# Loading q, k and a of the next unit in the middle of a unit: a change to when SyncE issues its loads

## The chip, the cores and the metric
One Trainium2 chip, of which the kernel uses one core. The metric is the device time of an execution in microseconds (us), with the data in the chip's memory before and after.

## The reference
Three stages follow each other. The first is a linear attention with a complex decay, over 4 batches, 8 heads, 768 steps and a head width of 48:

```python
mag = np.sqrt(a_re * a_re + a_im * a_im)
scale = np.minimum(mag, 0.999) / (mag + 1e-06)
a_re_n, a_im_n = (a_re * scale, a_im * scale)
for t in range(S):
    new_re = ar * S_re - ai * S_im
    new_im = ar * S_im + ai * S_re
    kv = np.einsum('bhd,bhe->bhde', k[:, :, t], v[:, :, t])
    S_re, S_im = (new_re + kv, new_im)
    y[:, :, t] = np.einsum('bhd,bhde->bhe', q[:, :, t], S_re)
```

Its y, reshaped to 3072 tokens of 384, goes through a feed-forward layer of width 2048 whose activation is a rational function, and that through eight dense experts of width 1024, weighted by a softmax that is balanced over rows and columns eight times. All is float32.

## The kernel before
All work is written out, instruction by instruction, in one program without loops at run time. Attention is done in eight **units** (NU), each half the heads of one batch element. A unit has two parts.

*Preparing* (`natural(u)`): a, in a layout with 24 consecutive steps in a partition, is normalised: squares on ScalarE, and what follows on VectorE and ScalarE in turn. The product that carries the name **decay** is the magnitude of a for the whole unit (tile M2, shown as M). Then the **rotation**, the running product of the unit complex numbers, is built: within groups of six steps in place, and over groups into PG; the last of these VectorE products has the name **group_products**. TensorE turns the products of whole segments (L374), ScalarE copies them out, and GpSimd scans over the segments (L818, tiles X and W). TensorE turns the result back (L387), VectorE copies it (SPX) and resumes: it spreads the product over the groups and multiplies q and k by it, half a unit at a time; the last of these is **k_turned**(u, 1). TensorE turns the products into the layout for matmuls (L364), and ScalarE copies them to KQ.

*The unit itself* (`unit(u)`, `tail(u)`): the triangle of each chunk of 128 steps is built from blocks of rising size. TensorE makes the blocks (L413 for the small ones, each instruction 96x32 by 96x32; L426 for the large ones), and between sizes VectorE multiplies k and q by decays. States of chunks follow (L442, L452), and y (L467, L469). VectorE's last step of y is **y_low**(u, 3).

The preparing of unit u + 1 and the tail of unit u - 1 are woven between the 16 steps of unit u, by tables of step numbers for each engine (PREPARE_AT, END_AT). In VectorE's table for u + 1, decay comes at step 4 of unit u, the group products at step 5, the last rotation at step 8; y_low(u - 1, 3) comes at step 10. Each engine runs its list in order and waits on counters of the others; `V.at(name)` is the count of VectorE's work at which the named step is done.

SyncE issues all transfers and does nothing else, in order too. For each unit these are: `load_a`, two transfers, into `entry` for even units and `a_odd` for odd ones; `load_qk`, two transfers, into a part of `entry` and into K, one place for all units; `load_v`; and `move_y`, four transfers that write y to memory, high and low parts apart. `load_x(0)`, in the loop's fifth turn, reads the first tile of the feed-forward layer's input back. `load_piece` reads a piece of its weights.

The transfers of a have to wait until the rotation of the unit before last has been used, those of q and k until the unit before has.

Of the kernel before, what the change touches and what calls it, by code (L numbers as in the profile page):

```python
# [16 lines left out]
NU = 2 * B  # L17
# [95 lines left out]
def build(nc, io, tables=None):  # L113
    ctx = ExitStack()
    pe, ve, ac, po, sp = nc.tensor, nc.vector, nc.scalar, nc.gpsimd, nc.sync
    counts = {}

    def count(name, step=1):
        c = Count(ctx.enter_context(nc.semaphore(name)), step, tables[name] if tables else None)
        counts[name] = c  # L120
        return c

    T, V, A, G = count("tensor_done"), count("vector_done"), count("scalar_done"), count("gpsimd_done")
# [47 lines left out]
    def load_piece(j):  # L171
        q, kind = divmod(j, 2)
        L = L_piece[j % 2]
        if kind == 0:
            sp.dma_start(piece_place[0].rearrange("p (k f) -> p k f", k=KD),
                         io["moe_w_in"].rearrange("(k p) f -> p k f", p=P)[:, :, q * FQ:(q + 1) * FQ]).then_inc(L.sem, L.tick("piece", j))
        else:
            sp.dma_start(piece_place[1].rearrange("p (f d) -> p f d", d=D),
                         io["moe_w_out"].rearrange("(f p) d -> p f d", p=P)[:, q * RQ:(q + 1) * RQ, :]).then_inc(L.sem, L.tick("piece", j))
# [17 lines left out]
    def load_x(n):  # L197

        sp.wait_ge(L_x.sem, L_x.at("x", ((n + 1) * TT - 1) // S * 2 + 1))
        for i in range(2):  # L200
            sp.dma_start(x_tile(n)[:, i, :, :].bitcast(F32), x_store[i].rearrange("(k p) t -> p k t", p=P)[:, :, n * TT:(n + 1) * TT]).then_inc(
                L_tile[n].sem, L_tile[n].tick("x tile", n))
# [24 lines left out]
    with ExitStack() as st:  # L227
# [49 lines left out]
        def rotation(u):  # L277

            return (a_odd[:, :] if u % 2 else entry[:, 0:2 * NAT]).rearrange("p (c n) -> p c n", c=2)
# [583 lines left out]
        def sync_attention():  # L863
            def load_natural(u, L, pairs, name):
                b, h0 = divmod(u, 2)
                for dst, key in pairs:
                    sp.dma_start(dst, io[key][b, h0 * HU:(h0 + 1) * HU].rearrange("h (g t) d -> (h g) (t d)", t=SEG)).then_inc(L.sem, L.tick(name, u))

            def load_a(u):
                load_natural(u, L_a[u % 2], ((rotation(u)[:, 0, :], "a_re"), (rotation(u)[:, 1, :], "a_im")), "a")  # L870

            def load_qk(u):
                load_natural(u, L_qk, ((Q, "q"), (K[:, :], "k")), "q and k")

            def load_v(u):
                b, h0 = divmod(u, 2)
                sp.dma_start(Vs[:, :, :], io["v"][b, h0 * HU:(h0 + 1) * HU].rearrange("h (c s) e -> s (h c) e", s=CH)).then_inc(L_v.sem, L_v.tick("v", u))

            def move_y(u):
                b, hh = divmod(u, 2)  # L880
                for src, dst in ((yh, x_store[0]), (yl, x_store[1])):
                    for r in range(2):
                        rows = dst[hh * DU:(hh + 1) * DU, b * S:(b + 1) * S].rearrange("(g r e) t -> r e g t", r=2, e=HD)[r]
                        sp.dma_start(rows, src[r * 64:r * 64 + HD, :, :].bitcast(F32)).then_inc(L_x.sem, L_x.tick("x", u))

            load_qk(0)
            load_v(0)
            load_a(1)
            sp.wait_ge(V.sem, V.at("k_turned", 0, 1))
            load_a(2)  # L890
            load_qk(1)
            for u in range(NU):
                if u == NU - 1:
                    for j in range(2):
                        sp.wait_ge(V.sem, V.at("split", j))
                        load_piece(j + 2)
                if u:
                    sp.wait_ge(V.sem, V.at("y_low", u - 1, 3))
                    move_y(u - 1)
                    load_v(u)  # L900
                if u == 4:
                    load_x(0)
                    sp.dma_start(Wg[:, :, :], io["moe2_w_gate"].rearrange("(k p) e -> p k e", p=P)).then_inc(L_wg.sem, L_wg.tick("w_gate"))
                if u + 1 < NU:
                    sp.wait_ge(V.sem, V.at("k_turned", u + 1, 1))
                if u + 3 < NU:
                    load_a(u + 3)
                if u + 2 < NU:
                    load_qk(u + 2)
                elif u + 2 == NU:  # L910
                    load_piece(0)
                    load_piece(1)
            for j in range(2, 2 * EARLY_Q):
                sp.wait_ge(V.sem, V.at("split", j))
                load_piece(j + 2)
            sp.wait_ge(V.sem, V.at("y_low", NU - 1, 3))
            move_y(NU - 1)
# [4 lines left out]
        scalar_end = scalar_attention()  # L922
        gpsimd_attention()
        sync_attention()


# [458 lines left out]
```

## Time and profile before
| | us |
|---|---|
| median of 3 runs | 2763.32 |
| lowest and highest | 2762.49, 2766.8 |
| the profiled execution, its own time | 2771.15 |
| its span | 2769.9 |
| mean granted TensorE clock, of full speed | 0.914 |

The profile is of one execution. A row of the order of time has the start, the time taken, engine, source line, operation, output<-inputs, shapes, and how many equal instructions were merged; in square brackets stands how long the engine had been idle before it, and what ended that. "issue" there means that the engine waited for nothing that the profile shows. L490, L493 and L496 are VectorE's helpers for products, fused operations and copies, L681 ScalarE's for copies, L818 GpSimd's for products, so that tiles tell the steps apart.

### The profile page before, as it was taken

The page shows a single profiled execution, that of the slowest core. Times are in us where ns is not written, and L with a number is a line of the kernel's source. Part 1 is how long each engine was busy: PE and PEld are TensorE (multiplying, and loading weights), DVE is VectorE, ACT ScalarE, POOL GpSimd, SP SyncE. Part 2 cuts the span into 40 slices and gives each one's busy share as a digit, 9 for nine tenths or more (in the row PEclk, how much of TensorE's full clock was granted, in tenths as well). Part 3 has the DMA queues.
Part 4 walks back from the last instruction along what each step waited for, and adds up shares of the span by engine and source line. Part 5 has one row for each costly group of instructions (what it writes and reads, how often), then busy time and mean ns, then how long its engine had stood idle before and what let it go on. Part 6 is the DMA issues. An engine that isn't in the chain of part 4 may idle for free.

```text
span 2769.9 us, 50060 instructions
## 1 busy us (share of the span) xinstructions
PE 2436.5 (88%) x22031; PEld 2158.7 (78%) x22031; DVE 1533.8 (55%) x2238; ACT 924.2 (33%) x1493; POOL 476.7 (17%) x429
## 2 busy tenths in 40 slices
PE   2366666666799999999999999999999999999999
PEld 1355555555678888689999999998999999999898
DVE  5788788888698888662344333333333333333332
ACT  3244333443498999721111111112111111111211
POOL 2333423243056666400000000000000000000000
PEclk8666766577799999999999999999999999999999
DMA  2012201211250000100000000000000000000001
GB/s 74 24 37 62 62 21 43 85 46 45 56 177 1 1 1 1 46 24 1 24 23 16 8 24 23 1 24 23 1 23 24 1 23 23 23 1 24 1 12 57
DMA packets 62280, 82.03 MB, mean 30 GB/s; under 512 B 27504, under 2 KB 44144, under 8 KB 62064
## 3 DMA queue, kind: packets, MB, share of 16 engines
q1 hardware_dynamic: 62064, 78.83, 8.8%
q8 instruction: 174, 2.85, 0.4%
q14 instruction: 42, 0.34, 0.0%
HBM read 64.67 MB, written 14.16 MB: 28 GB/s over the span
## 4 chain that ended last, share of the span: by engine, by line
PE 76%; DVE 13%; issue 4%; POOL 4%; ACT 2%; DMA 0%; SPq 0%; DVEq 0%; ACTq 0%; POOLq 0%
PE bank L955 24%; PE bank L957 23%; PE bank L956 23%; DVE W L490 5%; POOL W L818 2%; DVE KQ L490 2%; PE bank L413 1%; POOL X L818 1%; PE bank L426 1%; DVE QK L490 1%; DVE a_odd L490 1%; DVE entry L490 1%; PE bank L364 1%; PE bank L442 1%; DVE states L490 1%
## 5 line engine op out<-in xcount | busy, mean ns | idle before, releaser
L1326 ACT ACTIVATE Hh<-bank 128x512 fp32r<-128x512 f32 x384 | 229.7, 598 | 1307.8 <-PE bank L957 1307.8
L1274 DVE SCALAR_TENSOR_TENSOR Hl<-bank,Hh 128x512 fp32r<-128x512 f32 x384 | 265.5, 692 | 519.8 <-ACT Hh L1326 519.4
L955 PE MATMUL bank<-W2h,Hh 128*128 128x384 f32 x1536 | 514.3, 335 | 0.0
L957 PE MATMUL bank<-W2h,Hl 128*128 128x384 f32 x1536 | 514.1, 335 | 0.0
L956 PE MATMUL bank<-W2l,Hh 128*128 128x384 f32 x1536 | 513.6, 334 | 0.0
L1290 DVE SCALAR_TENSOR_TENSOR acc<-bank,Pw,acc 128x384 f32<-128x384 f32 x336 | 207.6, 618 | 412.8 <-PE bank L957 411.9
L957 PE MATMUL bank<-x_rest,W1l 128*128 128x512 f32 x960 | 374.8, 390 | 0.0
L956 PE MATMUL bank<-x_rest,W1h 128*128 128x512 f32 x960 | 374.6, 390 | 0.0
L955 PE MATMUL bank<-x_rest,W1h 128*128 128x512 f32 x960 | 373.8, 389 | 0.0
L955 PEld LDWEIGHTS bank<-W2h,Hh 128*128 128x128 f32 x1536 | 288.4, 188 | 3.1
L956 PEld LDWEIGHTS bank<-W2l,Hh 128*128 128x128 f32 x1536 | 288.3, 188 | 3.1
L957 PEld LDWEIGHTS bank<-W2h,Hl 128*128 128x128 f32 x1536 | 288.2, 188 | 0.0
L957 PEld LDWEIGHTS bank<-x_rest,W1l 128*128 128x128 f32 x960 | 180.2, 188 | 37.7
L956 PEld LDWEIGHTS bank<-x_rest,W1h 128*128 128x128 f32 x960 | 180.2, 188 | 36.3
L955 PEld LDWEIGHTS bank<-x_rest,W1h 128*128 128x128 f32 x960 | 180.3, 188 | 36.0
L413 PE MATMUL bank<-KQ 96*32 96x32 f32 x9216 | 123.8, 221 | 64.7 <-issue 52.9
L413 PEld LDWEIGHTS bank<-KQ 96*32 96x32 f32 x9216 | 112.3, 134 | 78.4 <-issue 61.1
L1089 POOL TENSOR_TENSOR uq<-uq,ab 128x512 f32<-128x512 f32 x96 | 124.4, 1296 | 159.3 <-ACT uq L1060 107.8
L490 DVE TENSOR_TENSOR KQ<-KQ,TOT 96x1536 f32<-96x1536 f32 x66 | 116.2, 1774 | 35.0 <-PE bank L413 27.1
L1095 POOL TENSOR_TENSOR gl<-p,gh 128x512 fp32r<-128x512 f32 x96 | 124.4, 1296 | 53.2 <-ACT gh L1080 53.2
L955 PE MATMUL bank<-gh,Wo_h 128*128 128x512 f32 x288 | 113.4, 394 | 7.3 <-POOL gl L1095 4.0
L957 PE MATMUL bank<-gh,Wo_l 128*128 128x512 f32 x288 | 112.8, 392 | 0.0
(171 smaller groups left out, 3713.2 us busy)
## 6 DMA issues: line engine op xcount, KB each, us to landing
entry<-in_moe_w SPq DMA_DIRECT2D x32, 768.0 KB, 5.6
x_rest<-x_store SPq DMA_DIRECT2D x10, 768.0 KB, 12.3
entry<-in_q SPq DMA_DIRECT2D x8, 576.0 KB, 6.6
K<-in_k SPq DMA_DIRECT2D x8, 576.0 KB, 7.8
Vs<-in_v SPq DMA_DIRECT2D x8, 576.0 KB, 6.4
x_store<-yh SPq DMA_DIRECT2D x16, 288.0 KB, 3.5
x_store<-yl SPq DMA_DIRECT2D x16, 288.0 KB, 4.6
out<-acc SPq DMA_DIRECT2D x6, 768.0 KB, 3.5
```

The source lines that it names most:

```text
L364: ins = pe.matmul(out[0:HD2, t * P:(t + 1) * P], SOURCE[name][:, 4 * i + t, :, :].rearrange("p c d -> p (c d)"), ident[:, :], is_transpose ...
L413: ins = pe.matmul(out[j * SUB:(j + 1) * SUB, n * SUB:(n + 1) * SUB], kt[:, s0:s0 + SUB], qt[:, s0:s0 + SUB], start=True, stop=True, tile_p ...
L490: ve.tensor_tensor(out, a, b, op).then_inc(V.sem, V.tick(*name))
L818: po.tensor_tensor(out, a, b, op).then_inc(G.sem, G.tick(*name))
L955: pe.matmul(out, ah, bh, start=first, stop=False)
L956: pe.matmul(out, ah, bl, start=False, stop=False)
L957: return pe.matmul(out, al, bh, start=False, stop=last)
L1089: po.tensor_tensor(uq_b[:, f % 2, :], uq_b[:, f % 2, :], ab_b[:, f % 2, :], ALU.mult).then_inc(G.sem, G.tick("q", f))
L1095: po.tensor_tensor(gl_b[:, f % 2, :], p_b[:, f % RING, :], gh_b[:, f % 2, :].bitcast(F32), ALU.subtract).then_inc(G.sem, G.tick("g_low", f))
L1274: ve.scalar_tensor_tensor(out=Hl[hb][:, f, :], in0=bank[f][:, :], scalar=0.0, in1=Hh[hb][:, f, :].bitcast(F32), op0=ALU.max, op1=ALU.subtr ...
L1290: ve.scalar_tensor_tensor(out=row, in0=down_bank(u, n, t)[:, 0:D], scalar=Pw[:, n * PT + t, e:e + 1], in1=row, op0=ALU.mult, op1=ALU.add). ...
L1326: ac.activation(Hh[hb][:, f, :], bank[f][:, :], ACT.Relu).then_inc(A.sem, A.tick("hidden_high", u, n, f))
```

## The change
Before, SyncE issued the loads of a for unit u + 3 and of q and k for unit u + 2 together, behind y and v of the turn. After, it issues q and k of unit u + 1 when decay(u + 1) is done, and a of unit u + 2 when group_products(u + 1) are done, ahead of its wait for y. The loads ahead of the loop lose those of a(2) and q, k(1). The wait for the last rotation is left only ahead of the first two weight pieces.

```diff
             load_qk(0)
             load_v(0)
             load_a(1)
-            sp.wait_ge(V.sem, V.at("k_turned", 0, 1))
-            load_a(2)
-            load_qk(1)
             for u in range(NU):
                 if u == NU - 1:
                     for j in range(2):
                         sp.wait_ge(V.sem, V.at("split", j))
                         load_piece(j + 2)
+                else:
+                    sp.wait_ge(V.sem, V.at("decay", u + 1))
+                    load_qk(u + 1)
+                if u + 2 < NU:
+                    sp.wait_ge(V.sem, V.at("group_products", u + 1))
+                    load_a(u + 2)
                 if u:
                     sp.wait_ge(V.sem, V.at("y_low", u - 1, 3))
                     move_y(u - 1)
...
-                if u + 1 < NU:
+                if u + 2 == NU:
                     sp.wait_ge(V.sem, V.at("k_turned", u + 1, 1))
-                if u + 3 < NU:
-                    load_a(u + 3)
-                if u + 2 < NU:
-                    load_qk(u + 2)
-                elif u + 2 == NU:
                     load_piece(0)
                     load_piece(1)
```

## Rows read from the trace of the kernel before
**Rows 1.** The page: busy time, DMA queues (packets, MB), the chain's engines, and one issue.

```profile
PE 2436.5 (88%) x22031; PEld 2158.7 (78%) x22031; DVE 1533.8 (55%) x2238; ACT 924.2 (33%) x1493; POOL 476.7 (17%) x429
...
q8 instruction: 174, 2.85, 0.4%
...
PE 76%; DVE 13%; issue 4%; POOL 4%; ACT 2%; DMA 0%; SPq 0%; DVEq 0%; ACTq 0%; POOLq 0%
...
K<-in_k SPq DMA_DIRECT2D x8, 576.0 KB, 7.8
```

**Rows 2.** SyncE's issues in order of time: y leaves for memory.

```profile
234.25 1.73 SPq L884 DMA_DIRECT2D x_store<-yh  x2
...
494.40 0.80 SPq L884 DMA_DIRECT2D x_store<-yh  x2
...
585.85 2.22 SPq L884 DMA_DIRECT2D x_store<-yh  x2
...
670.31 1.33 SPq L884 DMA_DIRECT2D x_store<-yh  x2
```

**Rows 3.** Windows: width, busy time by engine, granted clock, share of DMA engines, GB/s.

```profile
141.00:153.00 12.00, 7.46 (x218) 5.98 (x217) 7.78 (x6) 8.41 (x16) 0.00 (x0) 0.78 0.55 199
234.00:251.00 17.00, 11.60 (x449) 10.78 (x442) 10.78 (x10) 10.62 (x17) 5.82 (x2) 0.73 0.88 247
...
494.00:515.00 21.00, 12.32 (x539) 11.75 (x539) 12.65 (x11) 11.29 (x18) 5.56 (x2) 0.66 0.87 272
585.00:602.00 17.00, 10.66 (x544) 9.99 (x535) 12.44 (x12) 10.96 (x18) 6.97 (x3) 0.84 0.68 177
...
371.00:383.00 12.00, 7.99 (x234) 6.47 (x234) 8.54 (x13) 4.52 (x9) 9.73 (x13) 0.78 0.01 3
```

**Rows 4.** TensorE in order of time: runs that begin behind a stop called issue.

```profile
75.47 1.94 PE L413 MATMUL bank<-KQ 96*32 96x32 f32 x128 [3.99 <-issue]
...
128.73 0.91 PE L413 MATMUL bank<-KQ 96*32 96x32 f32 x50 [1.65 <-issue]
...
151.05 6.03 PE L426 MATMUL bank<-KQ 96*32 96x32 f32 x85 [3.38 <-issue]
...
248.93 1.97 PE L413 MATMUL bank<-KQ 96*32 96x32 f32 x127 [3.71 <-issue]
...
511.93 2.02 PE L413 MATMUL bank<-KQ 96*32 96x32 f32 x127 [5.64 <-issue]
...
597.71 1.22 PE L413 MATMUL bank<-KQ 96*32 96x32 f32 x116 [2.20 <-issue]
```

**Rows 5.** VectorE in order of time, the waits behind three of these stops.

```profile
76.41 0.96 DVE L490 TENSOR_TENSOR KQ<-KQ,MT 96x768 f32<-96x768 f32 x1 [1.48 <-PE bank L413]
...
152.31 1.75 DVE L490 TENSOR_TENSOR KQ<-KQ,TOT 96x1536 f32<-96x1536 f32 x1 [3.40 <-PE bank L426]
...
249.51 0.96 DVE L490 TENSOR_TENSOR KQ<-KQ,MT 96x768 f32<-96x768 f32 x1 [2.37 <-PE bank L413]
```

**Rows 6.** VectorE in unit 3: decay (M), the scan's result (SPX), first use of q.

```profile
355.27 1.36 DVE L493 SCALAR_TENSOR_TENSOR M<-W 128x1152 f32<-128x1152 f32 x1
...
387.44 0.26 DVE L496 COPY SPX<-bank 128x96 f32<-128x96 f32 x1 [3.96 <-PE bank L387]
...
393.72 1.36 DVE L490 TENSOR_TENSOR QK<-entry 128x1152 f32<-128x1152 f32 x1
```

**Rows 7.** TensorE in unit 3: the segments' transposes and a stop behind them.

```profile
371.66 0.59 PE L374 MATMUL bank<-ident,PG 128*48 128x128 f32 x2 [5.70 <-DVE PG L490]
...
379.49 0.75 PE L413 MATMUL bank<-KQ 96*32 96x32 f32 x64 [0.36 <-issue]
```

**Rows 8.** ScalarE at the end of unit 3: its first reading of a.

```profile
410.41 1.25 ACT L678 ACTIVATE W<-a_odd,small 128x1152 f32<-128x1152 f32 x1
```

**Rows 9.** GpSimd in order of time: scaling of k and q, two products merged.

```profile
155.11 5.57 POOL L818 TENSOR_TENSOR KQ<-KQ,TOT 96x1536 f32<-96x1536 f32 x2 [30.67 <-PE bank L426]
...
326.81 7.25 POOL L818 TENSOR_TENSOR KQ<-KQ,TOT 96x1536 f32<-96x1536 f32 x2 [26.23 <-PE bank L426]
```

## The prediction
> **What bounds the kernel now.** I read the page first. TensorE is busy 88% of the span and holds 76% of the chain that ended last, but that is mostly the two feed-forward stages [rows 1]. The edit is confined to SyncE's list in the attention stage, the first 730 us or so. What it is worth is decided by what ends last there, and whatever that stage gives up is handed on whole, because the stages behind it are one row of TensorE work that simply starts earlier.
>
> Then I read SyncE's issues in order of time, to get the period of a unit [rows 2]. The first y leaves at 234.25, the fourth at 494.40, so three periods average (494.40 - 234.25) / 3 = 86.72 us. The next is 585.85 - 494.40 = 91.45, the one after 670.31 - 585.85 = 84.46. TensorE, VectorE, ScalarE and GpSimd do the same work in each of them. What differs is what SyncE sends at their start. The view by windows shows how much [rows 3]: in the three ordinary ones 17 us at 247 GB/s, 4.20 MB; in the long one, where the first tile of x is loaded too, 21 us at 272 GB/s, 5.7 MB; in the short one, where no a is left to load, 17 us at 177 GB/s, 3.0 MB. More bytes at the boundary, longer unit: that is the observation on which I build.
>
> The third view, TensorE's own order of time, says through what [rows 4]. TensorE stops in the middle of runs of L413, matmuls of 15 ns that wait for nothing: "issue" 3.71 us at 248.93, 3.99 at 75.47, 3.38 at 151.05, 5.64 at 511.93 in the unit with most bytes, 2.20 at 597.71 in the one with fewest. It runs out of instructions: the page has 174 instruction packets of 2.85 MB on a DMA queue of their own, 16.4 KB each, which over the 2 x 22031 instructions of TensorE is 65 bytes for one, so that a packet holds about 128 matmuls with their weight loads [rows 1]; and the pieces behind a stop are x127 and x128. VectorE then waits for the block that TensorE hasn't made: 2.37 us at 249.51, 1.48 at 76.41, 3.40 at 152.31 [rows 5]. So at unit boundaries the path runs through TensorE's instruction supply, and data transfers lie beside it in the same 16 DMA engines, 87 to 88% busy in the two fullest bursts [rows 3].
>
> **The change part by part.** Nothing is added or dropped on any engine but SyncE: all loads stay, and the increments on which SyncE now waits exist already. q and k are two transfers of 576 KB [rows 1], 1.18 MB, and a is as much, so 2.36 MB leave an ordinary boundary. 4.2 MB become 1.8.
>
> *Is the data there in time?* In unit 3, decay ends at 356.6 (355.27 + 1.36), and q and k are first read at 393.72 [rows 6]: 37 us for a transfer that lands in 7.8 [rows 1]. a would leave at about 371.6, when TensorE takes up the last group product [rows 7], and ScalarE reads the same kind of load at 410.41 [rows 8]: 39 us. In unit 0, before y exists, the distances are of the same size. Cost 0, and if a transfer took twice as long still 0.
>
> *What stands behind the new waits on SyncE?* The moving of y and the load of v. They wait for the last part of y, which comes at the end of a unit; group products come in its middle. Cost 0. The pieces of the first weights still wait for the last rotation. Cost 0.
>
> *What the boundary gives back.* The price of 1.18 MB is read from two periods: 86.72 - 84.46 = 2.26 us. The load of x prices 1.5 MB at 91.45 - 86.72 = 4.73.
> Units 2 to 4 lose 2.36 MB. The first half is worth 2.26. The second lies between nothing (the supply may already keep up) and 2.26 again. I take 0.5, nearer nothing, since a stop of 1.65 us, at 128.73, occurs with nothing else moving [rows 4]. 3 x 2.76 = 8.3; bounds 6.8 and 13.6.
> Unit 5 falls from 5.7 to 3.3 MB, between the short unit and the ordinary: 84.46 + 2.26 x 0.3 / 1.18 = 85.0, so 6.4; bounds 4.7 (down to 86.72) and 9.2 (down to 84.46 - 2.26).
> Unit 6 loses q and k alone, the uncertain second half: 0.8; bounds 0 and 2.3.
> Unit 1 starts with a burst of a, q and k only, 199 GB/s over 12 us [rows 3]. Its stop of 3.38 held VectorE for 3.40 [rows 5]. I take 2.0; bounds 0 and 3.4.
> Unit 0 has the stop of 3.99, but VectorE waited 1.48 for it [rows 5]. I take 1.3; bounds 0 and 1.5.
> Unit 7 had no such loads: 0.
> Sum 8.3 + 6.4 + 0.8 + 2.0 + 1.3 = 18.8; bounds 11.5 and 30.
>
> *What the middle of a unit takes on.* The q and k transfers now run while VectorE is busy with group products, and TensorE before long waits 5.70 us for it [rows 7]. A late block of instructions falls into that wait: 0. The a transfers run beside the scan on GpSimd. TensorE runs dry there for 0.36 us at 379.49 already, between two parts of L413 [rows 7]; with a burst this could become the 3.99 of unit 0. But VectorE, which would be late by it, idles 3.96 us just behind, until the scan is done [rows 6]. So I take 0. If the stop were the 5.64 of unit 5, (5.64 - 0.36) - 3.96 = 1.3 us a unit would show, 8 over six units. Transfers in the middle have the queue to themselves: 3 GB/s now [rows 3].
>
> Against the profiled execution: 2771.15 - 18.8 = 2752.4. The median of the runs shown is 7.8 us lower, 2763.3, and there I forecast 2744.5.
>
> **The rivals.**
> *The supply isn't slowed by data; no change.* The stops might be TensorE's own rate of fetching, and the periods differ for other reasons: the granted clock is 0.73 over the ordinary boundary shown and 0.84 in the short one [rows 3], which alone could make 2 us. For it: the stop of 1.65 us at 128.73 has no burst beside it [rows 4]. Against it: the longest stop is in the largest burst, and the long unit's 5 us lie where TensorE and VectorE both stand still, which no clock explains. It gives 2763. "Runtime: NRT & Kernel Launch" of the Trainium skill, section "Instruction fetch mechanics", states this rule: instructions arrive in 16 KiB blocks on a queue of the sequencer's own, and the fetch is hidden since dispatch is slower than the fill. By it the sum would be 0; the 16.4 KB packets agree with it, the stops of 2.2 to 5.6 us do not.
>
> *The gain is real but VectorE takes most of it.* With TensorE on time, VectorE's own chain of rotations is next, and phases shift so that its operations meet GpSimd's more often. Then only half of the low bound appears, about 6 us: 2757.
>
> *The scan on GpSimd is stretched; slower.* The scan is on the path: 15.8 us from TensorE's segment transposes at 371.66 to the 387.44 at which VectorE resumes [rows 6, 7]. The a transfers would write beside it. For it: two GpSimd products of 96x1536 took 5.57 us at 155.11, after the burst, and 7.25 at 326.81 inside one, 30% more [rows 9]. Against it: those two pairs are far larger than the scan's products, and VectorE worked beside them at different moments. If 30% held for all of it, 4.7 us in each of six units, 28 in all, less 18.8: 2772.9. It decides from 18.8 / 6 = 3.1 us a unit. At 199 GB/s 1.18 MB last 6 us, which makes 1.8 us a unit and 11 in all the nearer price: still faster, 2755.5.
>
> **How the numbers follow.** Chances: the forecast (gain of 11.5 to 30) 0.64, the partial gain (5.5 to 11.5) 0.07, no change 0.18, slower 0.11. What a measurement of this kernel can tell from no change is 0.2%, 5.5 us. So faster 0.71, same 0.18, slower 0.11. The predicted time is that of the likeliest, 2744.5; its own range is 2733 to 2752. The range for 8 in 10 leaves out the last of the high gains and reaches up to no change: 2735 to 2762.
>
> **What would show it.** In the profile after, y leaves in periods of about 84 us in units 2 to 4 and 85 in unit 5; the windows at those boundaries hold 1.8 MB; the stop near 3.7 us in L413 is 1.5 or less, and VectorE's 2.37 behind it below 1. The a and q, k transfers stand alone in the middle of a unit, no ScalarE or VectorE instruction waits for them, and from the segment transposes to VectorE's resuming it is still 15.8 us. I would be wrong if the stops keep their lengths in a quiet boundary, if they move to just before the scan and hold up TensorE's two segment transposes, or if the scan grows by over 3 us.

## The result and the profile after

| | before | changed |
|---|---|---|
| median of 8 runs, us | 2768.85 (2762.49 to 2771.19) | 2756.42 (2753.88 to 2759.77) |
| ratio, 95% interval | | 0.996 (0.9949 to 0.9971) |
| span of the profiled execution, us | 2769.9 | 2755.6 |

The changed kernel is 0.4% faster, 11 us by the ratio (8 to 14), 14.3 in the two profiles. The profiled execution of before, with 2771.15, lies at the upper end of its eight, so differences of profiles come out larger than the ratio. I had forecast 18.8, with 11.5 as the low bound: the direction came true, the size didn't. The time lies inside the range of 2735 to 2762. The three runs that I had of the kernel before stood low among the eight, which moves my absolute number a further 5 us from the measured one.

SyncE's issues of the changed kernel, in order of time, answer to [rows 2], with one unit's q, k and a between two y:

```profile
230.48 2.22 SPq L884 DMA_DIRECT2D x_store<-yh  x2
...
315.84 1.55 SPq L884 DMA_DIRECT2D x_store<-yh  x2
...
349.45 0.35 SPq L867 DMA_DIRECT2D entry<-in_q  x1
349.85 0.43 SPq L867 DMA_DIRECT2D K<-in_k  x1
364.33 0.33 SPq L867 DMA_DIRECT2D a_odd<-in_a_re  x1
364.70 0.43 SPq L867 DMA_DIRECT2D a_odd<-in_a_im  x1
...
400.80 1.71 SPq L884 DMA_DIRECT2D x_store<-yh  x2
...
485.19 1.58 SPq L884 DMA_DIRECT2D x_store<-yh  x2
...
569.50 2.07 SPq L884 DMA_DIRECT2D x_store<-yh  x2
...
655.34 0.80 SPq L884 DMA_DIRECT2D x_store<-yh  x2
```

The periods of units 2 to 6 are 85.36, 84.96, 84.39, 84.31 and 85.84, where they were 87.51, 86.26, 86.38, 91.45 and 84.46. All long ones have come down to about 85, and the one that was already there has not.

The windows of the changed kernel (columns as in [rows 3]) at the boundaries, and last the middle of unit 3:

```profile
230.00:247.00 17.00, 12.32 (x536) 11.50 (x526) 12.94 (x12) 10.73 (x18) 6.03 (x3) 0.64 0.49 108
315.00:332.00 17.00, 11.75 (x537) 10.80 (x523) 13.08 (x11) 11.09 (x18) 5.96 (x2) 0.75 0.46 108
400.00:417.00 17.00, 11.02 (x592) 10.00 (x580) 13.85 (x12) 10.80 (x18) 7.96 (x3) 0.86 0.49 109
...
569.00:586.00 17.00, 13.29 (x540) 12.62 (x540) 12.28 (x11) 11.30 (x18) 5.55 (x2) 0.60 0.48 108
...
364.00:376.00 12.00, 8.27 (x234) 6.63 (x234) 8.45 (x12) 4.72 (x9) 9.94 (x13) 0.78 0.27 101
```

17 us at 108 GB/s are 1.84 MB in place of 4.20 [rows 3], as worked out. The column ahead of the share of the DMA engines is the granted clock. Read it against the periods: 0.64 with 85.36, 0.75 with 84.96, 0.86 with 84.39, 0.60 with 85.84. What is left of the differences goes with the clock: the lower it was, the longer the unit.

TensorE and VectorE of the changed kernel at the boundary that answers to [rows 4] at 248.93 and [rows 5] at 249.51:

```profile
236.32 2.79 PE L426 MATMUL bank<-KQ 96*64 96x64 f32 x24 [0.20 <-ACT AT L681]
239.04 2.56 PE L413 MATMUL bank<-KQ 96*32 96x32 f32 x170
243.04 1.97 PE L413 MATMUL bank<-KQ 96*32 96x32 f32 x127 [1.45 <-issue]
246.47 1.40 PE L413 MATMUL bank<-KQ 96*32 96x32 f32 x87 [1.45 <-issue]
```

```profile
240.68 2.32 DVE L490 TENSOR_TENSOR KQ<-KQ,MT 96x768 f32<-96x768 f32 x1 [3.83 <-ACT W L678]
242.93 0.58 DVE L607 COPY_PREDICATED blk<-masks,bank 128x384 f32<-128x384 int32 x1
243.63 0.96 DVE L490 TENSOR_TENSOR KQ<-KQ,MT 96x768 f32<-96x768 f32 x1
```

The stop of 3.71 is 1.45, and VectorE's 2.37 behind it is gone altogether. VectorE's wait of 3.83 ahead of that isn't one for the supply: while it lasts TensorE works through its last large blocks (L426) and the first small ones without a stop. This is a boundary at a low granted clock. At the one at 400.80, where the clock was 0.86, a stop of 2.05 us is left, and VectorE waits 1.08 behind it; so not every boundary reached the 1.5 and the 1 that I had named as signs.

Unit 3's middle, the rows that answer to [rows 6] and [rows 7]:

```profile
364.45 0.59 PE L374 MATMUL bank<-ident,PG 128*48 128x128 f32 x2 [5.70 <-DVE PG L490]
...
372.75 0.75 PE L413 MATMUL bank<-KQ 96*32 96x32 f32 x64 [0.71 <-issue]
```

```profile
348.07 1.36 DVE L493 SCALAR_TENSOR_TENSOR M<-W 128x1152 f32<-128x1152 f32 x1
...
380.23 0.26 DVE L496 COPY SPX<-bank 128x96 f32<-128x96 f32 x1 [3.96 <-PE bank L387]
...
386.50 1.36 DVE L490 TENSOR_TENSOR QK<-entry 128x1152 f32<-128x1152 f32 x1
```

From the transposes to VectorE's resuming it is 380.23 - 364.45 = 15.8 us, as before, though 1.2 MB now arrive beside the scan. The stop there has grown from 0.36 to 0.71, and VectorE still idles 3.96 behind it. q and k are issued at 349.45, 37 us ahead of their first use.

### The profile page after: what moved, and what is told of

Same layout as the page of the kernel before. It is cut to its first block, busy times and chain, and to the rows that moved or that the text cites. A ratio compares the mean times of both kernels' runs of the same rounds, so it can differ in the third digit from the quotient of the medians.

```text
span 2755.6 us, 50060 instructions
## 1 busy us (share of the span) xinstructions
PE 2439.3 (89%) x22031; PEld 2161.0 (78%) x22031; DVE 1532.8 (56%) x2238; ACT 924.0 (34%) x1493; POOL 485.2 (18%) x429
## 4 chain that ended last, share of the span: by engine, by line
PE 76%; DVE 13%; POOL 4%; issue 3%; ACT 3%; DMA 0%; SPq 0%; DVEq 0%; ACTq 0%; POOLq 0%
PE bank L953 24%; PE bank L955 24%; PE bank L954 24%; DVE W L490 5%; POOL W L818 2%; DVE KQ L490 2%; POOL X L818 1%; DVE QK L490 1%; PE bank L364 1%; PE bank L413 1%; PE bank L426 1%; DVE entry L490 1%; DVE a_odd L490 1%; ACT W L678 1%; DVE blk L607 1%
```

## The experiments

Each was timed 5 to 12 times, beside 11 to 24 executions of the kernel before on the same chip. The last column is the mean period of units 2 to 6 in the profile of each, (last y - first y) / 5; for the kernel before it is (670.31 - 234.25) / 5 = 87.21, for the changed one (655.34 - 230.48) / 5 = 84.97.

| run | median, us | ratio to before (95%) | mean period, us |
|---|---|---|---|
| e1, the changed kernel again | 2758.26 | 0.9964 (0.995 to 0.9977) | 85.31 |
| e2, q and k alone moved | 2760.63 | 0.9969 (0.9958 to 0.9981) | 86.18 |
| e3, a alone moved | 2760.74 | 0.9974 (0.9964 to 0.9984) | 85.34 |
| e4, moved loads cut | 2759.12 | 0.9961 (0.9947 to 0.9975) | 85.39 |
| e5, extra bytes at the boundary | 2766.4 | 0.9998 (0.9988 to 1.0008) | 87.36 |
| e6, extra bytes in the middle | 2756.68 | 0.9963 (0.995 to 0.9976) | 84.84 |
| e7, x tile in the middle as well | 2756.11 | 0.9954 (0.9939 to 0.997) | 84.53 |
| e8, and y in two halves | 2757.34 | 0.9959 (0.9946 to 0.9973) | 85.25 |
| e9, the changed kernel a third time | 2758.28 | 0.9958 (0.9944 to 0.9972) | 85.57 |
| e10, e7 again | 2756.44 | 0.9959 (0.9947 to 0.9971) | 85.62 |
| e11, nothing at the boundary | 2754.36 | 0.9952 (0.994 to 0.9965) | 84.82 |

e1 to e4 ran together, so did e5 to e8, and e9 to e11.

**e1.** No edit. 

> The changed kernel, once more, on the chip of the three runs that follow. Theory: each ordinary boundary gains only VectorE's waits behind TensorE's stops (some 2 us a unit), the unit with the load of x 7 us, and where TensorE's large blocks fall on the lower granted clock 1 to 2 us are given back. So 10 to 14 us faster than before, ratio 0.995 to 0.996. Rival: the gain of 14 us in the first profile was chance; then within 5 us of before.

It came out 10 us faster than before, the low end of what I expected. The unit with the x tile took 87.9 us here, not the 84.3 of the first profile, so it gave 3.5 us and not the 7 expected.

**e2.** The loads of q and k move, those of a don't:

```diff
             load_a(2)
-            load_qk(1)
...
+                else:
+                    sp.wait_ge(V.sem, V.at("decay", u + 1))
+                    load_qk(u + 1)
...
                 if u + 3 < NU:
                     load_a(u + 3)
-                if u + 2 < NU:
-                    load_qk(u + 2)
```

> Only q and k are loaded in the middle of the unit, a stays at its end: 1.18 MB less at a boundary. Theory (what counts is VectorE's wait behind a stop, and the first 1.18 MB taken away shorten the stops most): 7 to 10 us faster than before, over half of the whole change. Rival (linear in the bytes at the boundary): half of it, 5 to 6 us. Rival (transfers in the middle cost something beside group products): less than a alone gives.

**e3.** The reverse:

```diff
             sp.wait_ge(V.sem, V.at("k_turned", 0, 1))
-            load_a(2)
             load_qk(1)
...
+                if u + 2 < NU:
+                    sp.wait_ge(V.sem, V.at("group_products", u + 1))
+                    load_a(u + 2)
...
-                if u + 3 < NU:
-                    load_a(u + 3)
```

> Only a is loaded in the middle, beside GpSimd's scan; q and k stay at the end. Theory (the middle costs nothing): as e2, 7 to 10 us faster. Rival (the scan is stretched by the transfers beside it): the time from the segment transposes to VectorE's resuming grows from 15.8 us by 1 to 3, and this run is slower than e2 by 5 us or more.

The ratios make 8.6 us for q and k, 7.2 for a and 10 for both. The medians of e2 and e3 are equal. Either half gives most of the whole, against the linear rival's half, though the intervals of e2 and e3 reach down to about that half as well (5.3 and 4.4 us); so I lean on e11 below for the floor. The scan isn't stretched: from the transposes to VectorE's resuming it is 15.5 to 15.8 us in each of units 2 to 7 of e3. And a alone isn't slower than q and k alone by 5 us: the ratios are 1.4 us apart.

**e4.** Every later load of q, k and a is cut to a sliver:

```diff
-                    sp.dma_start(dst, io[key][b, h0 * HU:(h0 + 1) * HU].rearrange("h (g t) d -> (h g) (t d)", t=SEG)).then_inc(L.sem, L.tick(name, u))
+                    src = io[key][b, h0 * HU:(h0 + 1) * HU].rearrange("h (g t) d -> (h g) (t d)", t=SEG)
+                    if u >= 2 or (u == 1 and name != "a"):
+                        dst, src = dst[:, 0:HD], src[:, 0:HD]
+                    sp.dma_start(dst, src).then_inc(L.sem, L.tick(name, u))
```

> The changed kernel with the loads of q and k from unit 1 on and of a from unit 2 on cut to the first step of 24 in each partition (most of q, k and a of later units is then what was there before, so the output is another). No large transfer is left in the middle. Theory (the middle costs nothing): the same as e1 within 3 us. Rival (the transfers in the middle take back part of the gain): 6 to 10 us faster than e1.

2759.12 against e1's 2758.26: nothing is to be had from the middle. Within what the intervals leave, some 4 us over all units, the transfers cost nothing there.

**e5.** Useless bytes in place of those that left:

```diff
                     load_v(u)
+                    if u < NU - 2:
+                        copy_extra(u)
...
+            def copy_extra(u):
+                b, h0 = divmod(u, 2)
+                for i, key in enumerate(("q", "k", "v", "a_re")):
+                    sp.dma_start(scratch[i], io[key][b, h0 * HU:(h0 + 1) * HU].rearrange("h (g t) d -> (h g) (t d)", t=SEG)).then_inc(
+                        L_extra.sem, L_extra.tick("extra"))
```

> The changed kernel with 2.36 MB of useless copies (memory to memory, never read) behind y and v at five unit boundaries, in place of the bytes that the change took away there. Theory (data in the DMA engines delays TensorE's instruction packets, whatever the data is): the stops of 2.5 to 5 us come back, the periods rise from 84.5 to 86 to 88 and with the x tile beyond 90, and the time is that of before or above it: 8 to 20 us over the changed kernel. Rival (it is the place in SBUF or the late issue of q, k and a that mattered): the changed kernel's time within 3 us.

It is the time of before, 0.9998, some 10 us over the changed kernel. The data touched no engine's tiles: the copies go from memory to memory. TensorE and VectorE of e5 at the boundary of unit 2:

```profile
247.69 1.97 PE L413 MATMUL bank<-KQ 96*32 96x32 f32 x127 [5.36 <-issue]
```

```profile
248.28 0.96 DVE L490 TENSOR_TENSOR KQ<-KQ,MT 96x768 f32<-96x768 f32 x1 [4.04 <-PE bank L413]
```

The stop is back, 5.36 in place of 1.45 (it was 3.71 before), with VectorE's wait behind it. That settles the cause: bytes that are under way when TensorE runs through its 15 ns matmuls. Two numbers missed: the periods are 90.40, 86.08, 87.30, 86.05 and 86.96, so the first is over 88, and the unit with the x tile took 86.05 us, not over 90. The x tile was issued behind the copies, at 505.44, when most of the short matmuls may have been past. That this is why it cost nothing is argued, not shown: at one and the same place it cost nothing in two profiles of the changed kernel, and 3.5 us in the third.

**e6.** The same call of copy_extra stands behind `load_a(u + 2)`, for u of 1 to 5.

> The same 2.36 MB of useless copies, five times, but behind the load of a in the middle of the unit, beside GpSimd's scan. Theory (TensorE's and VectorE's waits of some 4 us there cover a late packet): within 3 us of the changed kernel. Rival (the middle is covered only just, and the scan or the blocks beside it get longer): 5 to 20 us over it, and 15.8 us from the segment transposes to VectorE's resuming grow.

Two rows of TensorE and two of VectorE, in unit 3 of e6:

```profile
363.42 0.60 PE L374 MATMUL bank<-ident,PG 128*48 128x128 f32 x2 [5.70 <-DVE PG L490]
...
374.46 1.08 PE L413 MATMUL bank<-KQ 96*32 96x32 f32 x64 [3.42 <-issue]
```

```profile
375.60 1.96 DVE L490 TENSOR_TENSOR KQ<-KQ,TOT 96x1536 f32<-96x1536 f32 x1 [2.55 <-PE bank L413]
379.07 0.26 DVE L496 COPY SPX<-bank 128x96 f32<-128x96 f32 x1 [1.01 <-PE bank L387]
```

This is how cover works. The stop of 0.71 has become 3.42, VectorE waits 2.55 for the block, and its next wait, for the scan, shrinks from 3.96 to 1.01. The scan itself ends on time: 379.07 - 363.42 = 15.65 us. It is the same kind of stop, of about the same size. At five boundaries the copies cost 10 us in all, and here nothing.

**e7 and e10.** The x tile is loaded in the middle too:

```diff
                     sp.wait_ge(V.sem, V.at("group_products", u + 1))
                     load_a(u + 2)
+                if u == 4:
+                    load_x(0)
+                    sp.dma_start(Wg[:, :, :], io["moe2_w_gate"].rearrange("(k p) e -> p k e", p=P)).then_inc(L_wg.sem, L_wg.tick("w_gate"))
```

(and the same three lines behind `load_v(u)` are taken out; one of them loads the gate's weights).

> The changed kernel with the load of the first x tile (1.57 MB) moved from the boundary behind y and v to the middle of a unit, behind a. Theory: the one period that is still long (84.3, 87.9 and 88.8 in three profiles) becomes 84.5; 2 to 4 us faster than the changed kernel. Rival (VectorE bounds that unit as well by now): same within 1 us.

> e7 again, beside the changed kernel. Theory: 1 to 4 us faster than e9, from the one unit at whose start the x tile is loaded. Rival: within 1 us.

e9, which they are compared with, is the changed kernel without an edit, expected 9 to 12 us faster than before; the ratio makes it 11.6. The unit in question took 84.37 and 84.20 us, as the theory had it, against 84.31, 87.93 and 84.35 in the three profiles of the changed kernel. In time the two can't be told apart: e10 is 1.8 us below e9, with ratios of 0.9959 and 0.9958.

**e8.** On top of e7, y leaves in two parts:

```diff
-                    sp.wait_ge(V.sem, V.at("y_low", u - 1, 3))
-                    move_y(u - 1)
+                    for g in range(HU // 2):
+                        sp.wait_ge(V.sem, V.at("y_low", u - 1, 2 * g + 1))
+                        move_y(u - 1, slice(g, g + 1))
```

> e7, and the y of a unit leaves in two halves, the first when its two parts are done, ahead of the last rotation. It takes 0.6 MB and half of the packets under 512 bytes from the boundary. Theory (VectorE's own work bounds the unit once the stops behind which it waits are gone; what is left of them is TensorE's rate of fetching): 0 to 3 us faster than e7. Rival (the remaining stops are due to y): 5 to 10 us faster than e7, periods of 82 to 83.

It gave nothing: 2757.34 against e7's 2756.11, and a mean period of 85.25, not the 82 to 83 of the rival.

**e11.** On top of e7, y and v are cut:

```diff
-                        sp.dma_start(rows, src[r * 64:r * 64 + HD, :, :].bitcast(F32)).then_inc(L_x.sem, L_x.tick("x", u))
+                        n = S if u >= NU - 2 else 8
+                        sp.dma_start(rows[:, :, 0:n], src[r * 64:r * 64 + HD, :, 0:n].bitcast(F32)).then_inc(L_x.sem, L_x.tick("x", u))
...
-                sp.dma_start(Vs[:, :, :], io["v"][b, h0 * HU:(h0 + 1) * HU].rearrange("h (c s) e -> s (h c) e", s=CH)).then_inc(L_v.sem, L_v.tick("v", u))
+                n = HC if u == 0 else 2
+                sp.dma_start(Vs[:, 0:n, :], io["v"][b, h0 * HU:(h0 + 1) * HU].rearrange("h (c s) e -> s (h c) e", s=CH)[:, 0:n, :]).then_inc(L_v.sem, L_v.tick("v", u))
```

> e7, and y and v are cut to a sliver as well at five boundaries (y of units 0 to 5 to 8 of 768 steps, v from unit 1 on to 2 of its 24 blocks; the rest of what is read later is filled from q and k in the middle of units, so the output is another). Nothing large is left at these boundaries. Theory (a floor of about 84.3 us: VectorE's work and the scan, and TensorE's own rate of fetching): periods of 83.5 to 84.5, at most 3 us faster than e10. Rival (every byte at the boundary costs, 2.3 us for 1.18 MB as I had priced it): periods of 81 to 82, 12 us faster than e10.

The windows at two boundaries of e11, and TensorE at the first:

```profile
231.00:248.00 17.00, 11.87 (x499) 11.01 (x501) 13.22 (x11) 10.61 (x17) 6.51 (x3) 0.72 0.05 8
316.00:333.00 17.00, 11.92 (x504) 10.97 (x495) 13.24 (x12) 10.62 (x17) 6.11 (x3) 0.73 0.05 8
```

```profile
243.57 1.33 PE L413 MATMUL bank<-KQ 96*32 96x32 f32 x118 [1.46 <-issue]
247.23 1.40 PE L413 MATMUL bank<-KQ 96*32 96x32 f32 x87 [1.73 <-issue]
...
582.45 1.36 PE L413 MATMUL bank<-KQ 96*32 96x32 f32 x116 [2.51 <-issue]
```

The last of these rows is from the boundary of the shortest unit, 84.30 us. VectorE there:

```profile
582.87 1.34 DVE L490 TENSOR_TENSOR KQ<-KQ,MT 96x768 f32<-96x768 f32 x1 [1.60 <-PE bank L413]
```

8 GB/s are left, and TensorE still stops for 1.46 and 1.73 us. The periods are 84.3 to 85.4, a little over my 83.5 to 84.5, and the mean of 84.82 is close to that of the changed kernel, 84.97 to 85.57. The median is 2.1 us below e10's, with intervals that overlap. So the last 1.8 MB of a boundary cost nothing that can be told here, and 12 us, as the rival had it, are excluded. (The copies that fill y's place, 1.2 MB a unit, run in the middle; e6 has more there and isn't slower.) There is a floor, and the change has come close to it. Part of it is TensorE's own supply: in the shortest unit, with next to no data under way, TensorE stops for 2.51 us and VectorE waits 1.60 behind it.

**The clock.** The windows at the boundaries of e9, whose periods alternate (86.45, 84.34, 86.38, 84.35, 86.34):

```profile
229.00:246.00 17.00, 13.15 (x537) 12.53 (x531) 11.71 (x10) 11.21 (x18) 5.58 (x2) 0.60 0.49 108
315.00:332.00 17.00, 10.53 (x609) 9.62 (x594) 13.49 (x12) 10.97 (x18) 7.92 (x3) 0.89 0.47 109
400.00:417.00 17.00, 12.97 (x526) 12.29 (x516) 11.79 (x10) 10.99 (x18) 5.56 (x2) 0.60 0.46 108
486.00:503.00 17.00, 9.17 (x509) 8.30 (x500) 13.10 (x12) 10.73 (x18) 8.15 (x3) 0.88 0.74 202
570.00:587.00 17.00, 13.64 (x541) 12.64 (x540) 11.77 (x11) 11.39 (x19) 5.55 (x2) 0.60 0.48 108
```

and the same work of TensorE in the first and in the second of them, 84 matmuls of the large blocks and 170 small ones:

```profile
232.78 6.49 PE L426 MATMUL bank<-KQ 96*32 96x32 f32 x84 [0.52 <-issue]
239.19 2.56 PE L413 MATMUL bank<-KQ 96*32 96x32 f32 x170
243.25 1.97 PE L413 MATMUL bank<-KQ 96*32 96x32 f32 x127 [1.50 <-issue]
...
318.33 2.48 PE L426 MATMUL bank<-KQ 96*32 96x32 f32 x60 [0.42 <-issue]
321.56 1.58 PE L426 MATMUL bank<-KQ 96*64 96x64 f32 x24 [0.74 <-ACT AT L681]
323.07 1.75 PE L413 MATMUL bank<-KQ 96*32 96x32 f32 x171
326.96 1.23 PE L413 MATMUL bank<-KQ 96*32 96x32 f32 x117 [2.15 <-issue]
```

with VectorE behind the last of these stops:

```profile
327.40 1.62 DVE L490 TENSOR_TENSOR KQ<-KQ,MT 96x768 f32<-96x768 f32 x1 [1.31 <-PE bank L413]
```

At 0.60 the large ones take 6.49 us, at 0.89 from 318.33 to 323.14, 4.8 with the wait inside. The small ones take 2.56 and 1.75. Together that is 2.5 us, and the periods (84.3 and 86.4) are 2.0 us apart, with equal bytes but for the x tile in the fourth. That is as much as the bytes do. No run sets the clock, so this rests on its own ups and downs.

All the profiles (but e8's, whose y leaves otherwise) can be sorted by both, with the granted clock over the 17 us behind the first issue of y. Periods in us of units 2 to 6; units with the x tile and those with a clock between 0.66 and 0.80 are left out:

| sent at the boundary | clock 0.81 to 0.90 | clock 0.58 to 0.65 |
|---|---|---|
| 4.2 MB (before, e5) | 86.1 to 87.0 (3 units) | 87.3 and 90.4 |
| 3.0 MB (before, e2, e3) | 84.0 to 84.8 (5), and one of 86.45 | 87.1 and 87.3 |
| 1.8 MB (changed, e1, e2, e4, e6, e7, e9, e10) | 84.1 to 85.1 (15) | 84.9 to 86.8 (9) |
| 0.1 MB (e11) | 84.3 and 84.5 | 85.1 |

At the higher clock the first 1.18 MB taken away give about 2 us, and what goes beyond them nothing. At the lower clock no such edge is seen, but there the units are few.

## Why the prediction came out as it did

**What bounds the kernel** held, and is shown. The short matmuls outrun the supply of instructions; e5 lengthens the stops with foreign bytes and brings back the time of before. Even at 8 GB/s stops of 1.5 us remain (e11). The Trainium skill's "Runtime: NRT & Kernel Launch", "Instruction fetch mechanics", by which the fetch is hidden, would have made e5 and the changed kernel equal; they differ by 10 us, so for matmuls of 15 ns the measurement decides.

**Data in time, and the waits on SyncE: cost 0**, held. From 20 us on no engine waits for q, k or a in any of the profiles. The one load that an engine is shown to wait for in this stage is a piece of weights: ScalarE stands 1.7 us for it in the first profile of the changed kernel and 4.9 in e1 and e9, where it stood 4.8 us for VectorE before.

**The middle of the unit: 0**, held, by the very mechanism named (e4, e6). The price for going beyond the cover wasn't reached even with three times the bytes of a.

**What the boundary gives back** is the step that failed, in size. By its terms, from y's issues in the three profiles of the changed kernel (first, e1, e9):

| term | forecast | first | e1 | e9 |
|---|---|---|---|---|
| units 0 and 1 | 3.3 | 3.8 | 1.7 | 4.9 |
| units 2 to 4 | 8.3 | 5.4 | 6.5 | 3.0 |
| unit 5 | 6.4 | 7.1 | 3.5 | 7.1 |
| unit 6 | 0.8 | -1.4 | -0.5 | -1.9 |
| sum | 18.8 | 15.0 | 11.2 | 13.1 |

(The spans are 14.3, 11.6 and 10.6 us shorter; all of it is against one profile of before, a slow one of its eight.)

Units 2 to 4 gave 5.0 on the mean against 8.3, below the 6.8 that I had as low bound, and unit 6 lost 1.3 where I had bounded it at 0. I had taken the short unit of 84.46 as a point on a line of bytes, priced 1.18 MB at 2.26 us, and let more come below it. The price was about right. The boundary of before at 321.76 has 4.2 MB, at 0.88 against the 0.84 of the short unit [rows 3]:

```profile
321.00:338.00 17.00, 9.31 (x503) 8.39 (x490) 13.23 (x12) 10.79 (x18) 8.01 (x3) 0.88 0.83 247
```

Its unit is 86.26 long, so 1.8 of the 2.26 come without a lower clock. What failed is the step below. The short unit stood at the floor already: the shortest ordinary period of any profile is 83.97 (e3, with 3.0 MB at the boundary), and with 8 GB/s it is 84.30. My 8.3 us needed a mean of 83.95 for units 2 to 4.

The second thing that failed is that the sum has no term for the clock. I had named it as the first rival's argument, put at "2 us", and then left it out. e9 shows 84.3 and 86.4 us with the same work at 0.88 to 0.89 and at 0.60. The three profiles have units 2 to 4 at 85.05 on the mean. Had all stood at 84.3, the three would have given 7.3. So of the 3.3 us that are missing I estimate 1 us to be what the floor forbids, and 2 us to be the units at a low clock. Unit 6 was at the floor and at a high clock before, so it could only get longer: 85.84, 85.00 and 86.34 us, at 0.59, 0.73 and 0.59.

**The partial gain**, to which I gave 0.07, came nearer in size, the ratio's 11 us lying at its upper edge. Its mechanism, that with TensorE on time VectorE is next, is half right: at the lower clock VectorE no longer waits behind the stop (230.48), but in the shortest units it still does (1.31 us in e9 at 327.40, 1.60 in e11). How much of the floor is VectorE's own work is only argued; e11 shows that the floor is there. Slower and no change are excluded.

What stays open: why the granted clock falls at one boundary and not at the next in one and the same kernel. No run was made to steer it. Nor is it shown why the x tile at the boundary cost 3.5 us in one profile of the changed kernel and nothing in two.

## What to carry to other kernels

Before a unit's shortest period is used as a point on a slope, check whether it is the floor, and whether its granted clock is that of the units it is compared with. Where TensorE runs hundreds of matmuls of 10 to 15 ns in a row, keep large transfers off that stretch, and put them where it waits for other engines anyway: 1.18 to 3.5 MB cost nothing there. And measure a change of 0.4% against many runs of before: three of them stood 5 us below the median of eight.

## What the runs showed of the hardware that was not expected

Copies from memory to memory, which touch no tile, delay TensorE by as much as loads into its tiles (e5: a stop of 5.36 us). And with the DMA engines 95% idle TensorE still runs dry, for 1.5 to 2.5 us at a time in such matmuls, in the rows shown (e11). The stops left are longer at the higher clock (2.15 us at 0.89, 1.50 at 0.60 in e9), where TensorE runs through the matmuls faster.
